# k and v of batches 1 to 3 laid over 128 partitions, kv products in four quarters of the array

**Profiler page.** The page is one execution under the profiler, slowest core; times in us unless marked ns, Lnnn a source line. Parts: engine busy times, 40 slices in busy tenths (PEclk is TensorE's granted clock), DMA queues, the critical chain, the costliest instruction groups (busy, mean ns, idle before and its releaser), DMA issues.

```text
span 845.5 us, 11297 instructions
## 1 busy us (share of the span) xinstructions
PE 837.9 (99%) x4346; PEld 716.1 (85%) x4346; DVE 364.9 (43%) x703; ACT 351.9 (42%) x692; POOL 307.5 (36%) x270
## 2 busy tenths in 40 slices
PE   8999999999999999999999999999999999999998
PEld 7787777777877789999998888888888888999996
DVE  5487686657766652233233223322242224223222
ACT  4867655455554444335665223222232223223222
POOL 4887723223333222223878222222222222222221
PEclk9999999999999999999999999999999999999999
DMA  9992202222011200002442000100010001001001
GB/s 191 247 240 58 43 2 43 43 43 42 19 35 33 43 1 1 1 1 75 126 128 72 0 1 1 50 0 1 1 50 0 1 1 50 0 1 38 1 1 38
DMA packets 83061, 36.38 MB, mean 43 GB/s; under 512 B 72384, under 2 KB 72640, under 8 KB 83008
## 3 DMA queue, kind: packets, MB, share of 16 engines
q1 hardware_dynamic: 81744, 35.25, 16.9%
q10 hardware_dynamic: 1264, 0.41, 0.2%
HBM read 30.93 MB, written 4.72 MB: 42 GB/s over the span
## 4 chain that ended last, share of the span: by engine, by line
PE 97%; DVE 2%; issue 1%; POOL 0%; ACT 0%; ACTq 0%; POOLq 0%; DVEq 0%
PE h L1023 30%; PE y L1058 16%; PE y L1041 16%; PE h L1028 15%; PE y L1062 8%; PE y L1045 7%; PE u L973 1%; PE h L933 1%; PE u L990 1%; PE h L1008 1%; PE u L1008 1%; PE y L982 0%; PE y L973 0%; PE y L941 0%; PE y L958 0%
## 5 line engine op out<-in xcount | busy, mean ns | idle before, releaser
L449 POOL TENSOR_TENSOR g_lo<-fold,g_hi 128x512 fp32r<-128x512 f32 (+1 forms) x159 | 187.8, 1181 | 474.3 <-DVE fold L843 282.9
L1023 PE MATMUL h<-x_hi,w_hi 128*128 128x512 f32 (+1 forms) x464 | 170.5, 367 | 0.3 <-ACT x_hi L556 0.3
L1023 PE MATMUL h<-x_hi,w_lo 128*128 128x512 f32 (+1 forms) x464 | 170.6, 368 | 0.0
L840 DVE SCALAR_TENSOR_TENSOR g_hi<-fold,h 128x512 fp32r<-128x512 f32 (+1 forms) x80 | 50.8, 635 | 267.7 <-PE y L1062 233.6
L583 ACT ACTIVATE fold<-h 128x512 f32<-128x512 f32 (+1 forms) x80 | 44.5, 557 | 260.4 <-PE h L1028 260.4
L830 DVE SCALAR_TENSOR_TENSOR g_hi<-h,fold 128x512 fp32r<-128x512 f32 (+1 forms) x78 | 49.5, 634 | 153.7 <-PE y L1045 124.0
L1028 PE MATMUL h<-x_lo,w_hi 128*128 128x512 f32 (+1 forms) x464 | 113.7, 366 | 0.0
L1023 PEld LDWEIGHTS h<-x_hi,w_hi 128*128 128x128 f32 x464 | 87.1, 188 | 12.8 <-ACT x_hi L556 0.8
L1023 PEld LDWEIGHTS h<-x_hi,w_lo 128*128 128x128 f32 x464 | 87.1, 188 | 11.5
L1028 PEld LDWEIGHTS h<-x_lo,w_hi 128*128 128x128 f32 x464 | 85.0, 188 | 10.6
L1041 PE MATMUL y<-g_hi,w_hi 128*128 128x512 f32 (+1 forms) x240 | 90.4, 376 | 0.0
(11 more groups left out here) (141 smaller groups left out, 1243.3 us busy)
## 6 DMA issues: line engine op xcount, KB each, us to landing
w_raw<-in_moe_w_in_dram SPq DMA_DIRECT2D x24, 256.0 KB, 4.2
w_raw<-in_moe_w_out_dram SPq DMA_DIRECT2D x24, 256.0 KB, 4.3
out_dram<-ubuf SPq DMA_DIRECT2D x17, 256.0 KB, 2.5
ubuf<-in_k_dram SPq DMA_DIRECT2D x20, 144.0 KB, 3.1
ubuf<-in_q_dram SPq DMA_DIRECT2D x40, 72.0 KB, 2.5
ubuf<-in_v_dram SPq DMA_DIRECT2D x20, 144.0 KB, 3.1
early<-in_moe_w_in_dram SPq DMA_DIRECT2D x8, 256.0 KB, 4.1
early<-in_moe_w_out_dram SPq DMA_DIRECT2D x8, 256.0 KB, 5.0
```

The costliest lines, as they stand in the source:

```text
L449: nc.gpsimd.tensor_tensor(g_lo[:, n % 2, 0:t], fold[:, n % 2, 0:t], g_hi[:, n % 2, 0:t].bitcast(F32), ALU.subtract).then_inc(glo_done, 1)
L840: nc.vector.scalar_tensor_tensor(out=g_hi[:, n % 2, 0:t], in0=a, scalar=-1.0, in1=h, op0=ALU.add, op1=ALU.max).then_inc(ghi_done, 1)
L1023: nc.tensor.matmul(hidden_bank(n)[:, 0:t], w(f // 4, kk)[:, f_cols(f)], x_hi[:, kk, 0:t], start=(kk == 0 and w is w_in_hi), stop=False)
```

**Starting point.**

| what | before |
|---|---|
| median of 3 runs (lowest to highest) | 846.24 us (846.05 to 846.82) |
| the profiled execution's own time | 847.05 us |
| its span in the profile | 845.5 us |
| TensorE (PE) busy | 837.9 us, 99% of the span |
| TensorE weight loads (PEld) busy | 716.1 us, 85% |
| VectorE (DVE) busy | 364.9 us, 43% |
| ScalarE (ACT) busy | 351.9 us, 42% |
| GpSimd (POOL) busy | 307.5 us, 36% |
| granted TensorE clock, mean | 0.999 |
| share of TensorE in the chain that ended last | 97% |

**Reference program.**

```python
# linear attention: q, k, v are (batch 4, heads 8, tokens 576, width 64), float32
q_s = exp(q - max(q, axis=-1));  q_s = q_s / (sum(q_s, axis=-1) + 1e-9)
k_s = exp(k - max(k, axis=2));   k_s = k_s / (sum(k_s, axis=2) + 1e-9)      # over the tokens
kv  = einsum('bhsd,bhse->bhde', k_s, v)
x   = einsum('bhsd,bhde->bhse', q_s, kv)      # then to (2304 tokens, 512)
# two feed-forward layers, w_in 512 x 2048 and w_out 2048 x 512
h = x @ w_in;   x = softplus(h) @ w_out
h = x @ w_in2;  out = elu(h) @ w_out2
```

**Change tried.** In units 4 to 15 k and v are laid over 128 partitions of 4 tokens each, and the remaining 64 tokens lie as a fifth token in partitions 0 to 63. The fifth token of the other 64 partitions of k is filled once with a very low number, so that it never is a maximum. The product of k and v is taken in four parts, by head (columns of the array) and by half of the partitions (rows of the array): 18 matmuls with 64 rows instead of 12 with 96. The two halves of the partitions go to two banks, and VectorE adds them with two instructions. The loads of k and of v take four transfers for a unit instead of two each, and the maximum over the partitions is joined from four groups of 32 instead of three. Units 0 to 3 stay as they were, but their functions now share code with the others.

```diff
...
-        k_home = [xy[0:SP, u, FREE:FREE + W] for u in range(4)] + [ubuf[0:SP, 0:W], xy[0:SP, 0, FREE:FREE + W]]
+        k_home = [xy[0:SP, u, FREE:FREE + W] for u in range(4)] + [ubuf[:, 0:W2], xy[:, 0, FREE:FREE + W2]]
...
         def kv_sums(u):
-            return y_bank[1][:, 0:V1] if u < PAIRS else u_bank[0][:, 2 * P:2 * P + V1]
+            return y_bank[1][:, 0:V1] if u < PAIRS else kv_whole[:]
+
+        def kv_part(r):
+
+            return u_bank[r][:, 5 * D:5 * D + V1]
...
             def load_k(u):
                 i = home(u)
-                if u == 5:
-                    sp.wait_ge(prod_done, 1)
+                if u == 4:
+                    sp.wait_ge(consts_ready, 8)
+                elif u == 5:
+                    sp.wait_ge(b_ones, 2)
                 elif before(u) is not None:
                     sp.wait_ge(prod_done, before(u) + 1)
                 for h in (0, 1):
-                    src = k[u // PAIRS, u % PAIRS * 2 + h].rearrange("(p j) d -> p j d", j=J)
-                    sp.dma_start(kb[i][:, :, h, :], src).then_inc(k_in[i], 16)
+                    src = k[u // PAIRS, u % PAIRS * 2 + h]
+                    if u < PAIRS:
+                        sp.dma_start(kb[i][:, :, h, :], src.rearrange("(p j) d -> p j d", j=J)).then_inc(k_in[i], 16)
+                    else:
+                        sp.dma_start(kb[i][:, 0:QJ, h, :],
+                                     src[0:MAIN].rearrange("(p j) d -> p j d", j=QJ)).then_inc(k_in[i], 16)
+                        sp.dma_start(kb[i][0:LEFT, QJ, h, :], src[MAIN:S]).then_inc(k_in[i], 16)
...
+            nc.gpsimd.memset(kb[A_HOME][:, QJ], LOWEST).then_inc(consts_ready, 1)
             pool.wait_ge(zeroed, 1)
             nc.gpsimd.affine_select(out=ident[:], in_=ident[:], compare_op=ALU.not_equal, fill=1.0, base=0,
...
+                    nc.scalar.activation(words[:, 0:QJ], words[:, 0:QJ], ACT.Exp).then_inc(kexp_done, 1)
+                    nc.scalar.activation(words[0:LEFT, QJ], words[0:LEFT, QJ], ACT.Exp).then_inc(kexp_done, 1)
...
+            def kv_add(u):
+
+                dve.wait_ge(prod_done, u + 1)
+                nc.vector.tensor_copy(kv_whole[:], kv_part(0)).then_inc(kvpart_done, 1)
+                dve.wait_ge(kvpart_done, nth2(u))
+                nc.vector.tensor_tensor(kv_whole[:], kv_part(1), kv_whole[:], ALU.add).then_inc(kvsum_done, 1)
...
             def kv_normalise(u):
+                kv_add(u)
                 kv_factors(u)
...
             def kv_product(u):
                 i = home(u)
-                pe.wait_ge(kexp_done, u + 1)
-                pe.wait_ge(v_in[i], 32 * nth(u))
+                if u < PAIRS:
+                    pe.wait_ge(kexp_done, u + 1)
+                    pe.wait_ge(v_in[i], 32)
+                else:
+                    pe.wait_ge(kexp_done, PAIRS + 2 * (u - PAIRS + 1))
+                    pe.wait_ge(v_in[i], 64 * nth(u))
...
+                if u == PAIRS:
+                    pe.wait_ge(xT_done, act_copied(PAIRS - 1))
                 if u == 5:
                     pe.wait_ge(b_ones, 1)
-                for j in range(J):
-                    for h in (0, 1):
-                        last = nc.tensor.matmul(kv_sums(u)[h * D:(h + 1) * D], kb[i][:, j, h, :], vb[i][:, h, j, :],
-                                                start=(j == 0), stop=(j == J - 1))
+                if u < PAIRS:
+                    for j in range(J):
+                        for h in (0, 1):
+                            last = nc.tensor.matmul(kv_sums(u)[h * D:(h + 1) * D], kb[i][:, j, h, :], vb[i][:, h, j, :],
+                                                    start=(j == 0), stop=(j == J - 1))
+                else:
+
+                    for j in range(J2):
+                        for r in (0, 1) if j < QJ else (0,):
+                            rows = slice(r * D, (r + 1) * D)
+                            for h in (0, 1):
+                                last = nc.tensor.matmul(kv_part(r)[h * D:(h + 1) * D], kb[i][rows, j, h, :],
+                                                        vb[i][rows, h, j, :], start=(j == 0), stop=(j == QJ - r))
                 last.then_inc(prod_done, 1)
...
-            pe.wait_ge(consts_ready, 7)
+            pe.wait_ge(consts_ready, 8)
```

More of the change, by code:

```diff
@@ L31, in build @@
     C = 4 * P
+    J2 = QJ + 1
+    W2 = J2 * 2 * D
+    VW2 = 2 * J2 * V1
+    LOWEST = -3.4e38
     G = FB // 4
@@ L122, in build @@
         g_lo = sb("g_lo", [P, 2, C], F32R)
-        ubuf = sb("ubuf", [P, W + S + VW])
+        ubuf = sb("ubuf", [P, max(W2 + S + VW2, 4 * C)])
         qT = sb("qT", [P, S])
@@ L126, in build @@
         kv = sb("kv", [P, PAIRS, P])
-        k_max = sb("k_max", [SP, 2 * D])
-        k_part = k_max[:, 0:12].rearrange("p (a b) -> p a b", a=3)
-        k_top = k_max[:, 12:16]
+        kv_whole = sb("kv_whole", [P, V1])
+        k_max = sb("k_max", [P, 2 * D])
+        k_part = k_max[:, 0:16].rearrange("p (a b) -> p a b", a=4)
+        k_top = k_max[:, 16:20]
         ident = sb("ident", [P, P])
@@ L144, in build @@
         FREE = 2 * S
-        k_home = [xy[0:SP, u, FREE:FREE + W] for u in range(4)] + [ubuf[0:SP, 0:W], xy[0:SP, 0, FREE:FREE + W]]
+        k_home = [xy[0:SP, u, FREE:FREE + W] for u in range(4)] + [ubuf[:, 0:W2], xy[:, 0, FREE:FREE + W2]]
         q_home = ([flat3[:, u * MAIN:(u + 1) * MAIN] for u in range(4)]
-                  + [ubuf[:, W:W + S], xy[:, 1, FREE:FREE + S], xy[0:LEFT, 3, B * S - MAIN:B * S]])
+                  + [ubuf[:, W2:W2 + S], xy[:, 1, FREE:FREE + S], xy[0:LEFT, 3, B * S - MAIN:B * S]])
         v_home = ([flat0[0:SP, u * VW:(u + 1) * VW] for u in range(2)] + [flat2[0:SP, u * VW:(u + 1) * VW] for u in range(2)]
-                  + [ubuf[0:SP, W + S:W + S + VW], xy[0:SP, 2, FREE:FREE + VW]])
-        kb = [x.rearrange("p (j h d) -> p j h d", j=J, h=2) for x in k_home]
+                  + [ubuf[:, W2 + S:W2 + S + VW2], xy[:, 2, FREE:FREE + VW2]])
+        kb = [x.rearrange("p (j h d) -> p j h d", h=2, d=D) for x in k_home]
         qb = [x.rearrange("p (j h d) -> p j h d", j=QJ, h=2) for x in q_home[:PAIRS]]
         q2b = {i: q_home[i].rearrange("p (j d) -> p j d", d=32) for i in (A_HOME, B_HOME)}
-        vb = [x.rearrange("p (h j d) -> p h j d", h=2, j=J) for x in v_home]
+        vb = [x.rearrange("p (h j d) -> p h j d", h=2, d=V1) for x in v_home]
         def home(u):
@@ L188, in max_row @@
         def max_row(u):
-            return y_bank[0][0:SP, 0:P] if u < PAIRS else u_bank[0][0:SP, P:2 * P]
+            return y_bank[0][0:SP, 0:P] if u < PAIRS else u_bank[0][:, P:2 * P]
         def kv_sums(u):
-            return y_bank[1][:, 0:V1] if u < PAIRS else u_bank[0][:, 2 * P:2 * P + V1]
+            return y_bank[1][:, 0:V1] if u < PAIRS else kv_whole[:]
+        def kv_part(r):
+            return u_bank[r][:, 5 * D:5 * D + V1]
         def q_turned(what):
@@ L211, in build @@
         prod_done, kden_done, krec_done, kv_done = sem("prod_done"), sem("kden_done"), sem("krec_done"), sem("kv_done")
+        kvpart_done, kvsum_done = sem("kvpart_done"), sem("kvsum_done")
         qmax_done, qsub_done, qexp_done, qsum_done = sem("qmax_done"), sem("qsub_done"), sem("qexp_done"), sem("qsum_done")
@@ L339, in load_v @@
                 for h in (0, 1):
-                    src = v[u // PAIRS, u % PAIRS * 2 + h].rearrange("(p j) d -> p j d", j=J)
-                    sp.dma_start(vb[i][:, h, :, 0:D], src).then_inc(v_in[i], 16)
+                    src = v[u // PAIRS, u % PAIRS * 2 + h]
+                    if u < PAIRS:
+                        sp.dma_start(vb[i][:, h, :, 0:D], src.rearrange("(p j) d -> p j d", j=J)).then_inc(v_in[i], 16)
+                    else:
+                        sp.dma_start(vb[i][:, h, 0:QJ, 0:D],
+                                     src[0:MAIN].rearrange("(p j) d -> p j d", j=QJ)).then_inc(v_in[i], 16)
+                        sp.dma_start(vb[i][0:LEFT, h, QJ, 0:D], src[MAIN:S]).then_inc(v_in[i], 16)
             def load_last():
@@ L465, in _ @@
             nc.gpsimd.memset(vb[B_HOME][:, :, :, D:V1], 1.0).then_inc(b_ones, 1)
+            nc.gpsimd.memset(kb[B_HOME][:, QJ], LOWEST).then_inc(b_ones, 1)
             for g in range(2 * TILES):
@@ L501, in k_exp @@
                 act.wait_ge(ksub_done, u + 1)
-                nc.scalar.activation(kb[home(u)], kb[home(u)], ACT.Exp).then_inc(kexp_done, 1)
+                words = kb[home(u)]
+                if u < PAIRS:
+                    nc.scalar.activation(words, words, ACT.Exp).then_inc(kexp_done, 1)
+                else:
+                    nc.scalar.activation(words[:, 0:QJ], words[:, 0:QJ], ACT.Exp).then_inc(kexp_done, 1)
+                    nc.scalar.activation(words[0:LEFT, QJ], words[0:LEFT, QJ], ACT.Exp).then_inc(kexp_done, 1)
             def kv_first(u):
@@ L685, in k_maximum @@
             def k_maximum(u):
-                dve.wait_ge(k_in[home(u)], 32 * nth(u))
+                dve.wait_ge(k_in[home(u)], 64 * nth(u))
```

(30 more changed lines are left out.)

**Estimate beforehand.** The prediction took TensorE, busy 99% of the span, to bound the kernel. It summed 846.2 - 1.7 (twelve shorter kv products) + 0.15 (fill at the start) = 844.7 us, with a range of 842.8 to 848.0 us.

**Effect.** Run time stayed within half a per cent, down by 0.16%.

| | before | after |
|---|---|---|
| median of 17 runs each (lowest to highest) | 846.45 us (846.05 to 849.6) | 845.09 us (844.48 to 846.58) |
| ratio of the times (95% interval) | | 0.9984 (0.9978 to 0.999) |
| the profiled execution's own time | 847.05 us | 844.95 us |
| its span | 845.5 us | 843.2 us |
| granted TensorE clock, mean | 0.999 | 1.000 |

The change saves 1.36 us, and the interval puts the saving between 0.8 and 1.9 us. It is small but clear of zero.

The account below looks back on a forecast made before the run.

Parts of the forecast that it names:

- The count of rounds: In each kv product of units 4 to 15: 10 rounds after the change instead of 12.
- The price of a round: In each kv product on TensorE: 0.85/12 = 0.071 us a round, so 0.14 us less a product, 1.7 us for twelve.
- That holds only if four quarters really run at once: Condition for 10 rounds a kv product: four records a round overlap on TensorE, as the x product's passes were read to.
- The additions beside the path: Added VectorE instructions, second exponential and split transfers: about a microsecond on a unit's chain, unpaid, as VectorE waits 1.06 us.
- The 0.15 us at the start: Another GpSimd fill before the identity, for which TensorE waits its first 2.0 us, adds some 0.15 us.
- The strongest way to the other side: Issue rate limits the kv product: 36 records take 1.27 us, 0.42 us more each, kernel near 851.4 us; slower had chance 0.16.

Follow-up runs that it names:

- the first trial without quarters: Changed kernel with column halves instead of quarters, four steps over 128 rows and the last over 64: 847.42 us, ratio 1.0011 to the kernel before.

**Why the prediction was right, and where its sum was off.**

The prediction said 844.7 us in a range of 842.8 to 848.0 us; the kernel took 845.09 us, against 846.45 us before. The main cause is the one it named: the product of k and v of twelve units stands unhidden in TensorE's queue, and with tokens in 128 partitions it needs 10 rounds instead of 12. (A round is one pass of a matmul in each part of the array that is in use, side by side.) In the traces a product fell from 0.85 to 0.73 us, and the eleven from unit 4's product to unit 15's shortened that stretch from 239.96 to 238.62 us, 0.122 us each. Twelve make 1.46 us, and the measured gain is 1.36 us. When every product was computed twice, the kernel took 852.27 us beside 844.98 us, so what is put into a product arrives at the end in full.

Point by point:

- **The count of rounds: right.** When the same layout was computed without quarters, with two matmuls side by side over all 128 rows (column halves, 10 rounds again but 20 records instead of 36), a product took 0.73 us as well. So it is rounds that cost, and not records, rows or quarters.
- **The price of a round: too high.** The prediction divided 0.85 us by 12 rounds and took 0.071 us for each, so 0.14 us a product and 1.7 us in all. This is the term that was mis-sized. With every product computed twice, the ten additional rounds cost 0.585 us, so a round is 0.0585 us (in the trace of the kernel before, rounds start 0.0587 us apart), and 0.145 us of every product is a fixed price that stays: 0.05 us at its first round and 0.10 us at its last. Two rounds less are then 0.117 us, and twelve times that is 1.4 us.
- **"That holds only if four quarters really run at once": half right.** In the changed kernel they do overlap: with the lower rows' matmuls all before the upper rows', the same 36 records took 1.03 instead of 0.73 us and the kernel 849.11 us, because, as the spacing of the records shows, five of the eight upper rounds came behind the lower ones and only three beside them. But the gain in the product doesn't need them. Column halves of one shape reach the same 0.73 us; they kept 0.080 of the 0.122 us that each unit saves, and that kernel took 845.80 us. The other 0.042 us are lost in the feed-forward matmuls behind the product, for a cause that stays open.
- **The additions beside the path: right.** The join took 0.53 us on VectorE, whose busy time rose by 4.8 us, but before it makes g it still waits 0.87 us for TensorE (1.06 us before), and TensorE waits for nothing new in any of the twelve units.
- **The 0.15 us at the start: there in the trace, but whether it is paid isn't shown.** TensorE's first wait, for the identity, went from 1.99 to 2.13 us, and the measured gain is 0.10 us less than the 1.46 us of the twelve products, which is within its interval. But unit 4's product began at 57.56 us in the trace before, and at 56.84 and 56.39 us in two traces of the changed kernel: the waits for data at the start move by more than that from one execution to the next. Without this term, and with the right price of a round, the sum would be 846.45 - 1.4 = 845.05 us.
- **The strongest way to the other side, a rate of issue of 0.035 us a record: refuted.** 36 records take 0.73 us, 0.020 us each, and the ten rounds that were added cost 0.585/36 = 0.016 us a record.

The forecast gave 0.43 to "faster" and 0.41 to "within 0.2%", though its own sum, 1.5 us or 0.18% less, lay in the second. The measured 0.16% does too. Of the 0.39 us between forecast and measured time, 0.25 us is the base (846.2 us from three runs, 846.45 us from seventeen). The rest is the price of a round, too high by 0.3 us over twelve products, of which the 0.15 us put on for the start took back half by luck.

**What to carry to other kernels.**

Price a row of small matmuls by rounds and a fixed part, and get the two from a kernel that does the row twice, or from the starts of the single records; dividing the whole by the rounds overstates what the removal of a few rounds brings. Keep one shape of matmul through such a row, even if zeros have to be multiplied for it: a last step of 64 rows behind steps of 128 rows cost 0.15 us a product (0.88 instead of 0.73 us), more than the two rounds that the layout had saved. And before a variant counts as evidence against a layout, look for what else it changed: the first trial without quarters seemed to show that they bring everything.

**What the runs showed of the hardware.**

- A change of the matmuls' shape inside a product costs 0.11 to 0.15 us: from 128 to 64 rows 0.15 us, to 32-column weights and back 0.28 us for two, and 0.11 us for one that was added to the column halves. From 128 to 64 rows, the first round of the new shape starts 0.156 us after the one ahead of it instead of 0.059 us, and the next one 0.108 us later. The fixed 0.145 us of a product stands at its ends in the same way: 0.108 us behind its first round, 0.155 us behind its last. Ahead of it, and not counted in it, its first record starts 0.318 us after the last feed-forward matmul, where these follow each other 0.227 us apart. The Trainium skill, TensorEngine Tiling (Array Packing), section Tiling Modes, says that changing the tiling mode, and not just the tile, drains the TensorE. The traces agree; alternating between the four quarters, which only changes the tile, had no such price.
- Streaming 33 instead of 65 columns in 8 of 10 rounds took 0.03 us off a product with quarters and 0.05 us with column halves, in one or two gaps; rounds of 33 columns follow each other 0.058 us apart, as those of 65 do. Rounds of 32-column weights are no shorter either (0.056 to 0.061 us). The Trainium skill, TensorEngine Tiling (Array Packing), section Performance Considerations, gives each matmul an overhead of about 60 cycles and so the same latency for 1 and for 60 columns; these runs agree that the columns hardly count here.
- Rounds of two records over 96 rows (12 in 0.85 us) and over 128 rows (10 in 0.73 us) both fit 0.0585 us a round and 0.145 us fixed, as do rounds of four records of 64 rows.
- TensorE did not keep to the order of the program between the halves of its rows. When all matmuls of the lower rows stood before all of the upper rows, the upper half began 0.413 us into the product, before the last three rounds of the lower half (0.461, 0.517 and 0.576 us), and the product took 1.03 us, five rounds more than the 0.73 us of the alternating order. This is read from the length and spacing of the records, which don't name their half.
